# The last four tiles of a second MLP: block products first, transposes between the halves of an output product

## The chip, the cores and the metric

One core of a Trainium2 chip runs the whole program. The metric is device time in microseconds (us), the median of several executions. Engines are written as in the profile: PE is TensorE's matmul (PEld its weight loads), DVE VectorE, ACT ScalarE, POOL GpSimd, and SP the engine that issues the transfers.

## The reference

The program computes attention over 2304 tokens, a first MLP and a second one. The change lies in the second, on the 2304 x 512 input `x`:

```
h    = x @ w_in                                   # 2304 x 1024
sm   = exp(h - max(h)) / (sum(exp(h - max(h))) + 1e-9)
solu = h * sm
ln   = (solu - mean(solu)) / sqrt(var(solu) + 1e-6) * g_ln
out  = ln @ w_out                                 # 2304 x 512
```

## The kernel before

The second MLP works on 18 tiles of 128 tokens (`NTILE`), in 9 pairs (`NPT`). All products are made of three matmuls in place of one: each operand is split into a high part in the matmul's own format and a low part, the rest, and high x high, high x low and low x high are summed in a bank of PSUM.

For a pair, `x @ w_in` is done as seven block products of 128 x 512 by a Strassen-like scheme (`small_product`, L1784; the names are p1, p6, p7, p5, p2, p3, p4, six matmuls each). p2 accumulates on p1 in bank 0, p4 on p7 in bank 2, and p3 on p5 in bank 3. Between p5 and p3, DVE must have read bank 3 (`c22`, L1454): p3 waits for `c_out`. DVE puts the blocks of the pair together in `share` (L1438), `share_low` (L1446), `c22`, `c11` (L1459), `c12` (L1465, needs p3) and `c21` (L1471, needs p4), the last four with a running minimum of the negated values. The buffer `u2` is one of two by pair.

For each tile n then follow: `softmax(n)` on ACT (L1123, the exponential with its sum), on DVE `middle(n)` (L1477, the product with it), `spread(n)` (L1484, statistics) and `moments(n)` (L1490 to L1495), on POOL `power(n)` (L885, the inverse square root), on DVE `scale_ln(n)` (L1501, L1503). Then PE transposes the tile in eight blocks into banks 4 and 5 (`turn_ln(n)`, L1842, called a turn here); ACT copies the high part out (`ln_high(n)`, L1161, two halves) and DVE makes the low part (`ln_low(n)`, L1549, two halves). `turn_ln(n)` waits for `ln_done` of tile n and for both halves of `ln_low(n - 1)`, since the banks are the same. The output product `product(n)` (L1854) is 24 matmuls into bank 6 or 7, twelve for each half of the tile, and each half waits for its half of `ln_low(n)`; its first half also waits until ACT has copied `result(n - 2)` (L1170) out of the bank. SP stores each result (L723).

Each engine runs its instructions in the order in which they are written out, and semaphores alone join the engines. In the order of before, pair p + 1 has its block products while the two tiles of pair p are turned and multiplied: p1, p6, p7 of pair p + 1, turn(2p), p5, product(2p), p2, p3, turn(2p + 1), p4, product(2p + 1). After the last pass of that loop the two tiles of pair 8 remain: turn(16), first half of product(16), turn(17), second half of product(16), product(17).

Of the kernel before, what the change touches and what calls it, by code (L numbers as in the profile page):

```python
# [140 lines left out]
NTILE = TOK // P  # L141

NPT = NTILE // 2
# [142 lines left out]
def attention_moe_moe2_kernel(nc, q_t, k_t, q_n, v_main, v_tail, m_prev, z_prev, beta,  # L286
                              w1_in, w1_out, w2_in, w2_out, g_ln, out):
    with ExitStack() as ctx:
# [265 lines left out]
        def product_at(p, name):  # L554

            return len(PRODUCTS) * p + P_AT[name]
# [362 lines left out]
        def _(act):  # L919
# [169 lines left out]
            def a_high(p, part):  # L1089

                if part == 0:
                    if p >= 2:
                        act.wait_ge(h2_done, product_at(p - 2, "p4"))
                        act.wait_ge(y_added, adds(BALL - 1))
                    elif p == 1:
                        act.wait_ge(g_split, HALL)
                    else:
                        act.wait_ge(x_done, len(PARTS) * NP)
                        act.wait_ge(y_added, adds(b_index(0, 3, KC - 1)))
                b = p % 2  # L1100
                if part == 0:
                    act.activation(a_hi[b][:, 0:2].rearrange("p s k n -> p (s k) n"), y_tile(2 * p, slice(0, KC)), ACT.Copy)\
                        .then_inc(a_hi_done, 1)
                elif part == 1:
                    act.activation(a_hi[b][:, 2], y_tile(2 * p + 1, slice(2, 4)), ACT.Copy).then_inc(a_hi_done, 1)
                else:
                    act.wait_ge(a_summed, 4 * (p + 1))
                    act.activation(a_hi[b][:, 3:7], a_raw[b][:, 3:7], ACT.Copy).then_inc(a_hi_done, 1)

            def keep_p1(p):  # L1110
                act.wait_ge(h2_done, product_at(p, "p1"))
                if p:
                    act.wait_ge(c_out, out_at(p - 1, C21_OUT))
                act.activation(common[:], bank[0], ACT.Copy).then_inc(p1_kept, 1)

            def softmax(n):
                p, par = divmod(n, 2)
                act.wait_ge(c_out, out_at(p, C21_OUT if par else C12_OUT))
                if n == 1:
                    act.wait_ge(yb_done, b3_index(3, 2, 1) + 1)  # L1120
                if n >= 2:
                    act.wait_ge(u_done, n - 1)
                act.activation(e2[par][:], u2[p % 2][:, par], ACT.Exp, bias=st[:, par, 2:3], scale=-1.0,  # L1123
                               accum_out=st[:, par, 3:4]).then_inc(exp2, 1)
# [39 lines left out]
            def result(n):  # L1164

                par = n % 2
                act.wait_ge(o_done, n + 1)
                if n >= 2:
                    act.wait_ge(stored[par], 16 * (n // 2))
                act.activation(o2[:, par], bank[6 + par], ACT.Copy).then_inc(o_out, 1)  # L1170

            for p in range(NPT):
                if p:
                    result(2 * p - 1)
                if p + 1 < NPT:
                    keep_p1(p + 1)
                ln_high(2 * p)
                if p + 2 < NPT:
                    for part in range(3):
                        a_high(p + 2, part)  # L1180
                if p + 1 < NPT:
                    result(2 * p)
                ln_high(2 * p + 1)
                if p + 1 < NPT:
                    softmax(2 * p + 2)
                    softmax(2 * p + 3)
                else:
                    result(2 * p)
            result(NTILE - 1)


        @block.vector
        def _(dve):
# [240 lines left out]
            def share(p):  # L1434

                dve.wait_ge(h2_done, product_at(p, "p6"))
                dve.wait_ge(p1_kept, p + 1)
                dve.tensor_tensor(common[:], bank[1], common[:], ALU.add).then_inc(c_out, 1)  # L1438

            def share_low(p):  # L1440

                dve.wait_ge(h2_done, product_at(p, "p7"))
                dve.wait_ge(c_out, out_at(p, U2_OUT))
                if p >= 2:
                    dve.wait_ge(ln_turned, 2 * (2 * p - 2))
                dve.tensor_tensor(u2[p % 2][:, 1, 512:1024], bank[2], common[:], ALU.add).then_inc(c_out, 1)  # L1446

            def c22(p):
                dve.wait_ge(h2_done, product_at(p, "p5"))
                dve.wait_ge(c_out, out_at(p, W_OUT))  # L1450
                if p == 0:
                    dve.wait_ge(powc_done, 2)
                place = u2[p % 2][:, 1, 512:1024]
                dve.tensor_tensor_reduce(out=place, in0=bank[3], in1=place, scale=-1.0, scalar=LARGE, op0=ALU.add, op1=ALU.min,  # L1454
                                         accum_out=st[:, 1, 13:14]).then_inc(c_out, 1)

            def c11(p):
                dve.wait_ge(h2_done, product_at(p, "p2"))
                dve.tensor_tensor_reduce(out=u2[p % 2][:, 0, 0:512], in0=bank[0], in1=zero[:].to_broadcast([P, 512]), scale=-1.0,  # L1459
                                         scalar=LARGE, op0=ALU.add, op1=ALU.min, accum_out=st[:, 0, 13:14]).then_inc(c_out, 1)  # L1460

            def c12(p):
                dve.wait_ge(h2_done, product_at(p, "p3"))
                dve.wait_ge(c_out, out_at(p, C11_OUT))
                dve.tensor_tensor_reduce(out=u2[p % 2][:, 0, 512:1024], in0=bank[3], in1=common[:], scale=-1.0,  # L1465
                                         scalar=st[:, 0, 13:14], op0=ALU.add, op1=ALU.min, accum_out=st[:, 0, 2:3]).then_inc(c_out, 1)

            def c21(p):
                dve.wait_ge(h2_done, product_at(p, "p4"))
                dve.wait_ge(c_out, out_at(p, C22_OUT))  # L1470
                dve.tensor_tensor_reduce(out=u2[p % 2][:, 1, 0:512], in0=bank[2], in1=common[:], scale=-1.0,  # L1471
                                         scalar=st[:, 1, 13:14], op0=ALU.add, op1=ALU.min, accum_out=st[:, 1, 2:3]).then_inc(c_out, 1)

            def middle(n):
                par, u = n % 2, u2[n // 2 % 2][:, n % 2]
                dve.wait_ge(exp2, n + 1)
                dve.tensor_tensor(u, u, e2[par][:], ALU.mult).then_inc(u_done, 1)  # L1477
                dve.tensor_scalar(st[:, par, 12:13], st[:, par, 3:4], 1e-9, None, ALU.add).then_inc(step2, 1)
# [67 lines left out]
            def ln_low(n):  # L1546
                for i in range(2):
                    dve.wait_ge(lnt_hi_done, 2 * n + i + 1)
                    dve.tensor_tensor(lnt_lo[n % 2][:, 4 * i:4 * i + 4], bank[4 + i].rearrange("p (j c) -> p j c", c=P),  # L1549
                                      lnt_hi[n % 2][:, 4 * i:4 * i + 4].bitcast(F32), ALU.subtract).then_inc(lnt_split, 1)  # L1550

            for p in range(NPT):
                more = p + 1 < NPT
                if p:
                    middle(2 * p + 1)
                spread(2 * p + 1)
                if more:
                    share(p + 1)
                moments(2 * p + 1)
                if more:  # L1560
                    share_low(p + 1)
                ln_low(2 * p)
                scale_ln(2 * p + 1)
                if more:
                    c22(p + 1)
                    c11(p + 1)
                    c12(p + 1)
                ln_low(2 * p + 1)
                if more:
                    c21(p + 1)  # L1570
                    middle(2 * p + 2)
                    spread(2 * p + 2)
                    moments(2 * p + 2)
                    scale_ln(2 * p + 2)


        @block.tensor
        def _(pe):
# [277 lines left out]
                    if part == 1:  # L1856
                        mm.then_inc(o_done, 1)

            for p in range(NPT - 1):
                for name in ("p1", "p6", "p7"):  # L1860
                    small_product(p + 1, name)
                turn_ln(2 * p)
                small_product(p + 1, "p5")
                product(2 * p)
                small_product(p + 1, "p2")
                small_product(p + 1, "p3")
                turn_ln(2 * p + 1)
                small_product(p + 1, "p4")
                product(2 * p + 1)
            n = NTILE - 1  # L1870
            turn_ln(n - 1)
            product(n - 1, (0,))
            turn_ln(n)
            product(n - 1, (1,))
            product(n)


# [37 lines left out]
```

## Time and profile before

| what | value |
|---|---|
| median of 3 runs | 836.93 us (836.72 to 837.5) |
| the profiled execution | 834.85 us, its span 833.1 us |
| PE busy | 802.8 us, 96% of the span |
| DVE busy | 546.6 us, 66% |
| ACT busy | 426.3 us, 51% |
| POOL busy | 417.4 us, 50% |
| last chain, by engine | PE 87%, DVE 7%, POOL 2%, ACT 2% |
| store of one result tile | 256 KB, 2.0 us to landing |

The profile shows one execution. A timeline row has the start in us from the span's beginning, the duration in us, the engine, the line of the kernel, the operation, output <- inputs, and in brackets the idle time ahead of it with what ended it. Ends of matmuls are modelled: in a dense stretch a matmul's record is 0.39 us long, and they start 0.23 us apart. The granted clock (PEclk) is the share of TensorE's full speed.

### The profile page before, as it was taken

To read this page: it belongs to the slowest core of one execution; us is meant where nothing else is said; L and a number is where in the kernel's file an instruction comes from. 1 tells how busy PE (TensorE), PEld (TensorE's weight loads), DVE (VectorE), ACT (ScalarE), POOL (GpSimd) and SP (SyncE) were. 2 spreads that over 40 slices of the span, in tenths; PEclk is the share of its full clock that TensorE was granted. 3 is DMA by queue.
4 is the path that set the end of the run, shared out by engine and by line. 5 is a ranking of instruction groups with operands and counts; after the bars stand their busy time and mean duration, and the time that the engine had idled before them with its cause. 6 is when DMAs were issued, how large, how long until landed. Compare 5 with 4: busy or idle time off the path is not lost.

```text
span 833.1 us, 12926 instructions
## 1 busy us (share of the span) xinstructions
PE 802.8 (96%) x4466; PEld 682.2 (82%) x4466; DVE 546.6 (66%) x1065; ACT 426.3 (51%) x935; POOL 417.4 (50%) x434
## 2 busy tenths in 40 slices
PE   5888899999999999999999999999999999999996
PEld 4666788888878888888888889999998888888885
DVE  6899685696965866876665345435437777666663
ACT  5889676575755645656545235525222333333321
POOL 6899487767654654556354223226144444444200
PEclk8999999999999999999999999999999999999999
DMA  5522357758566355464443464753330000000001
GB/s 162 179 74 73 117 178 254 237 194 269 174 223 213 116 181 170 136 191 149 166 134 133 135 222 153 263 218 127 124 127 1 25 26 27 26 25 26 16 23 38
DMA packets 68495, 110.96 MB, mean 133 GB/s; under 512 B 29136, under 2 KB 40400, under 8 KB 67920
## 3 DMA queue, kind: packets, MB, share of 16 engines
q1 hardware_dynamic: 68128, 110.10, 40.3%
q8 instruction: 36, 0.59, 0.3%
q14 instruction: 27, 0.22, 0.1%
q10 hardware_dynamic: 304, 0.05, 0.0%
HBM read 86.00 MB, written 24.12 MB: 132 GB/s over the span
## 4 chain that ended last, share of the span: by engine, by line
PE 87%; DVE 7%; POOL 2%; ACT 2%; issue 1%; SPq 1%; DMA 1%; POOLq 0%; DVEq 0%; ACTq 0%
PE banks L1697 23%; PE banks L1709 22%; PE banks L1854 11%; PE banks L1784 10%; PE banks L1673 6%; PE banks L1646 5%; PE banks L1596 4%; PE banks L1842 2%; DVE pt_lo L1269 2%; PE banks L1602 1%; DVE neg_max L1251 1%; PE banks L1663 1%; POOL prob L780 1%; DMA q_raw<-in_q_t 1%; ACT prob L933 1%
## 5 line engine op out<-in xcount | busy, mean ns | idle before, releaser
L1709 PE MATMUL banks<-g_hi,wr 128*128 128x512 f32 (+1 forms) x640 | 195.8, 375 | 0.4 <-POOL g_lo L798 0.4
L1697 PE MATMUL banks<-xc_hi,wr 128*128 128x512 f32 x384 | 130.7, 401 | 0.0
L1709 PEld LDWEIGHTS banks<-g_hi,wr 128*128 128x128 f32 x640 | 118.4, 188 | 15.0 <-POOL g_lo L798 0.8
L780 POOL TENSOR_SCALAR prob<-prob,inv_sum,gate_all 128x576 f32<-128x576 f32 (+2 forms) x144 | 107.5, 758 | 39.4 <-DVE inv_sum L1262 39.4
L798 POOL TENSOR_TENSOR g_lo<-gu,g_hi 128x512 fp32r<-128x512 f32 x48 | 63.7, 1328 | 119.0 <-ACT g_hi L982 118.9
L1709 PE MATMUL banks<-g_lo,wr 128*128 128x512 f32 (+1 forms) x320 | 117.5, 367 | 0.0
L940 ACT ACTIVATE pt_hi<-banks 128x512 fp32r<-128x512 f32 x144 | 71.6, 520 | 50.9 <-PE banks L1646 49.4
L1269 DVE TENSOR_TENSOR pt_lo<-banks,pt_hi 128x512 fp32r<-128x512 f32 x144 | 81.7, 585 | 7.4 <-ACT pt_hi L940 6.2
L933 ACT ACTIVATE prob<-banks,neg_max 128x576 f32<-128x576 f32 (+2 forms) x144 | 78.3, 550 | 14.1 <-DVE neg_max L1251 10.1
L1697 PEld LDWEIGHTS banks<-xc_hi,wr 128*128 128x128 f32 x384 | 72.7, 189 | 14.4
L802 POOL TENSOR_TENSOR g_lo<-gu,g_hi 128x384 fp32r<-128x384 f32 x32 | 35.2, 1099 | 85.7 <-ACT g_hi L984 85.7
L1697 PE MATMUL banks<-xc_lo,wr 128*128 128x512 f32 x192 | 74.8, 390 | 0.0
L1646 PE MATMUL banks<-ident,prob 128*128 128x128 f32 x400 | 67.4, 288 | 7.3 <-DVE pt_lo L1269 7.1
L885 POOL TENSOR_TENSOR st<-st 128x1 f32<-128x1 f32 x18 | 9.9, 552 | 115.1 <-DVE st L1495 115.1
L1697 PE MATMUL banks<-x_hi,wr 128*128 128x384 f32 x256 | 65.6, 334 | 0.0
L1709 PEld LDWEIGHTS banks<-g_lo,wr 128*128 128x128 f32 x320 | 60.3, 188 | 6.3
L1303 DVE SCALAR_TENSOR_TENSOR gu<-th,banks 128x512 f32<-128x512 f32 x48 | 32.8, 684 | 48.3 <-ACT th L975 48.3
L1646 PEld LDWEIGHTS banks<-ident,prob 128*128 128x128 f32 x400 | 47.2, 145 | 17.3 <-issue 9.2
L1673 PE MATMUL banks<-pt_hi,vm 128*128 128x320 f32 (+3 forms) x224 | 60.7, 295 | 0.0
L1854 PE MATMUL banks<-w_out_hi,lnt_hi 128*128 128x512 f32 x144 | 57.5, 399 | 2.9 <-DVE lnt_lo L1549 2.9
L1854 PE MATMUL banks<-w_out_hi,lnt_lo 128*128 128x512 f32 x144 | 56.7, 394 | 0.0
L1854 PE MATMUL banks<-w_out_lo,lnt_hi 128*128 128x512 f32 x144 | 56.7, 393 | 0.0
(174 smaller groups left out, 1863.9 us busy)
## 6 DMA issues: line engine op xcount, KB each, us to landing
wr<-split_w SPq DMA_DIRECT2D x96, 512.0 KB, 3.5
split_w<-wr SPq DMA_DIRECT2D x32, 512.0 KB, 4.3
k_raw<-in_k_t SPq DMA_DIRECT2D x16, 288.0 KB, 3.1
out<-o SPq DMA_DIRECT2D x18, 256.0 KB, 2.0
q_raw<-in_q_t SPq DMA_DIRECT2D x16, 256.0 KB, 2.7
vm_raw<-in_v_main SPq DMA_DIRECT2D x16, 256.0 KB, 3.4
wr_raw<-in_w_in SPq DMA_DIRECT2D x16, 256.0 KB, 4.1
wr_raw<-in_w_out SPq DMA_DIRECT2D x16, 256.0 KB, 4.0
```

Of the source, the lines that this page charges most:

```text
L780: pool.tensor_scalar(pr, pr, inv_sum[i % 2][:, columns(t, h)], gate, ALU.mult, ALU.mult).then_inc(prob_done, 1)
L798: pool.tensor_tensor(g_lo[:, n % NG], gu[:, n % 2, 0:CH], g_hi[:, n % NG].bitcast(F32), ALU.subtract)\
L802: pool.tensor_tensor(g3_lo[:, i], gu[:, n % 2, 0:CHL], g3_hi[:, i].bitcast(F32), ALU.subtract)\
L933: act.activation(pr, sc, ACT.Exp, bias=neg_max[i % 2][:, columns(t, h)], scale=1.0, accum_out=row_sum[i % 2][:, columns(t, h), 0]).then_in ...
L940: act.activation(dst, unit_source(bank[turn_bank(i, u)], unit, n), ACT.Copy).then_inc(pt_hi_done, 1)
L1269: dve.tensor_tensor(dst, unit_source(bank[turn_bank(i, u)], unit, n), hi.bitcast(F32), ALU.subtract)\
L1646: mm = pe.transpose(b[:, j * P:(j + 1) * P], a, ident[:])
L1673: mm = pe.matmul(bank[VALUE_BANKS[h]][:, (t - first) * D:(end - first) * D], vm[v_buffer(p)][:, 2 * j + h].rearrange("p s d -> p (s d)"), ...
L1697: mm = pe.matmul(out_bank, w[:, a, k], x[:, k], start=(i == 0), stop=(i == 3 * KC - 1))
L1709: mm = pe.matmul(out_bank, w[:, a, k], g, start=(i == 0), stop=(i == 11))
L1784: mm = pe.matmul(bank[b], y[:, k], w[:, k], start=(k == 0 and n == 0 and name in ("p1", "p6", "p7", "p5")), stop=(k == 1 and n == 2), skip ...
L1854: mm = pe.matmul(bank[6 + n % 2], a[n % 2][:, j], w[:, j], start=(j == 0 and i == 0), stop=(j == NF2 - 1 and i == 2), skip_group_check=True)
```

## The change

The pass of the loop for the last pair but one (tiles 14 and 15, with pair 8's block products) and what follows it are written in another order on three queues.

PE: p1, p6, p7 of pair 8, turn(14), then p5, p2, p3, p4 of pair 8 without a break, then for tiles 14, 15 and 16: first half of the output product, the turn of the next tile, second half; then product(17).

ACT: result(13), the copy of p1 (`keep_p1(8)`), ln_high(14), softmax(16), softmax(17), and then ln_high(15), result(14), ln_high(16), result(15), ln_high(17), result(16), result(17).

DVE: up to c22(8), c11(8), c12(8) as before; ln_low(15) goes from behind c12(8) to behind moments(16). Then scale_ln(16), the whole chain of tile 17 (middle, spread, moments, scale_ln), and ln_low(16) and ln_low(17) last. Before, ln_low(16) lay ahead of scale_ln(17). POOL and SP are the same.

```diff
 # ACT
-            for p in range(NPT):
+            for p in range(NPT - 2):
...
+            n = NTILE - 1
+            result(n - 4)
+            keep_p1(NPT - 1)
+            ln_high(n - 3)
+            softmax(n - 1)
+            softmax(n)
+            for x in (n - 2, n - 1, n):
+                ln_high(x)
+                result(x - 1)
+            result(n)
 # DVE
-            for p in range(NPT):
+            for p in range(NPT - 1):
...
-                ln_low(2 * p + 1)
-                if more:
-                    c21(p + 1)
-                    middle(2 * p + 2)
-                    spread(2 * p + 2)
-                    moments(2 * p + 2)
+                if p + 2 < NPT:
+                    ln_low(2 * p + 1)
+                c21(p + 1)
+                middle(2 * p + 2)
+                spread(2 * p + 2)
+                moments(2 * p + 2)
+                if p + 2 < NPT:
                     scale_ln(2 * p + 2)
+            n = NTILE - 1
+            ln_low(n - 2)
+            scale_ln(n - 1)
+            middle(n)
+            spread(n)
+            moments(n)
+            scale_ln(n)
+            ln_low(n - 1)
+            ln_low(n)
 # PE
-            for p in range(NPT - 1):
+            for p in range(NPT - 2):
...
-            n = NTILE - 1
-            turn_ln(n - 1)
-            product(n - 1, (0,))
-            turn_ln(n)
-            product(n - 1, (1,))
-            product(n)
+            for name in ("p1", "p6", "p7"):
+                small_product(NPT - 1, name)
+            turn_ln(NTILE - 4)
+            for name in ("p5", "p2", "p3", "p4"):
+                small_product(NPT - 1, name)
+            for n in range(NTILE - 4, NTILE - 1):
+                product(n, (0,))
+                turn_ln(n + 1)
+                product(n, (1,))
+            product(NTILE - 1)
```

## Rows read from the trace of the kernel before

**Rows 1.** Windows: stretch, its length, busy time by engine (instructions), clock, DMA.

```profile
480.00:482.00 2.00, 1.64 (x7) 1.04 (x7) 0.00 (x0) 2.00 (x6) 1.22 (x1) 1.00 0.02 8
789.40:811.70 22.30, 22.30 (x107) 18.37 (x106) 14.82 (x35) 6.34 (x11) 1.10 (x2) 1.00 0.07 24
813.30:816.30 3.00, 0.10 (x1) 0.01 (x1) 2.83 (x10) 0.79 (x2) 0.55 (x1) 0.94 0.23 87
816.30:820.60 4.30, 4.28 (x13) 3.42 (x14) 1.41 (x3) 0.00 (x0) 0.00 (x0) 0.65 0.00 0
820.60:829.80 9.20, 9.19 (x45) 7.42 (x43) 1.29 (x2) 1.69 (x3) 0.00 (x0) 1.00 0.08 29
```

**Rows 2.** Timeline of PE from product(15)'s last matmul to tile 17's turn.

```profile
811.48 0.39 PE L1854 MATMUL banks<-w_out_hi,lnt_lo 128*128 128x512 f32 x1
812.31 1.09 PE L1842 MATMUL banks<-ident,u_first 128*128 128x128 f32 x8 [0.44 <-DVE u_first L1503]
816.32 0.77 PE L1854 MATMUL banks<-w_out_hi,lnt_hi 128*128 128x512 f32 x1 [2.92 <-DVE lnt_lo L1549]
...
819.41 0.39 PE L1854 MATMUL banks<-w_out_lo,lnt_hi 128*128 128x512 f32 x1
...
820.57 1.03 PE L1842 MATMUL banks<-ident,u_first 128*128 128x128 f32 x8
```

**Rows 3.** The chain of waits: start, us, what (two of its pieces).

```profile
807.20 1.14 DVE u_first L1477
...
815.58 0.61 DVE lnt_lo L1549
```

**Rows 4.** Timeline of PE: pair 8's p1, turn(14), p5, product(14)'s first matmul.

```profile
789.45 0.39 PE L1784 MATMUL banks<-w_in_hi,a_hi 128*128 128x512 f32 x1
...
793.53 1.03 PE L1842 MATMUL banks<-ident,u_second 128*128 128x128 f32 x8
794.32 0.48 PE L1784 MATMUL banks<-t_hi,a_hi 128*128 128x512 f32 x1
...
795.78 0.39 PE L1854 MATMUL banks<-w_out_hi,lnt_hi 128*128 128x512 f32 x1
```

**Rows 5.** Timeline of DVE: c22(8) and the read of its minimum.

```profile
796.97 0.68 DVE L1454 CUSTOM_DVE_ANT_0 u_first<-banks,u_first 128x512 f32<-128x512 f32 x1
797.58 0.08 DVE L1454 DVE_READ_ACCUMULATOR2_ANT st<- 128x1 f32 x1
```

**Rows 6.** Timeline of DVE: c21(8), middle(16), scale_ln(16), middle(17), ln_low(16).

```profile
806.45 0.74 DVE L1471 CUSTOM_DVE_ANT_0 u_first<-banks,common,st 128x512 f32<-128x512 f32 x1
...
807.12 1.22 DVE L1477 TENSOR_TENSOR u_first<-u_first,e 128x1024 f32<-128x1024 f32 x1
...
811.19 0.21 DVE L1501 TENSOR_SCALAR st<-st 128x1 f32<-128x1 f32 x1 [0.67 <-POOL st L885]
...
812.17 1.22 DVE L1477 TENSOR_TENSOR u_first<-u_first,e 128x1024 f32<-128x1024 f32 x1
...
815.49 1.28 DVE L1549 TENSOR_TENSOR lnt_lo<-banks,lnt_hi 128x512 fp32r<-128x512 f32 x2
```

**Rows 7.** Timeline of ACT: softmax(17), ln_high(17), the last result.

```profile
807.23 1.16 ACT L1123 ACTIVATE e<-u_first,st 128x1024 f32<-128x1024 f32 x1 [0.41 <-DVE st L1471]
808.29 0.18 ACT L1123 ACTIVATION_READ_ACCUMULATOR e<-u_first,st 128x1 f32 x1
...
821.20 1.09 ACT L1161 ACTIVATE lnt_hi<-banks 128x512 fp32r<-128x512 f32 x2 [7.12 <-PE banks L1842]
...
829.83 0.60 ACT L1170 ACTIVATE o<-banks 128x512 f32<-128x512 f32 x1 [4.84 <-PE banks L1854]
```

**Rows 8.** Timeline of PE around a short wait in the first MLP.

```profile
480.52 0.39 PE L1709 MATMUL banks<-g_hi,wr 128*128 128x512 f32 x1
481.27 0.50 PE L1709 MATMUL banks<-g_hi,wr 128*128 128x512 f32 x1 [0.36 <-POOL g_lo L798]
481.61 0.39 PE L1709 MATMUL banks<-g_lo,wr 128*128 128x512 f32 x1
```

More of the change, by code:

```diff
@@ L1170, in result @@
                 act.activation(o2[:, par], bank[6 + par], ACT.Copy).then_inc(o_out, 1)
-            for p in range(NPT):
+            for p in range(NPT - 2):
                 if p:
                     result(2 * p - 1)
-                if p + 1 < NPT:
-                    keep_p1(p + 1)
+                keep_p1(p + 1)
                 ln_high(2 * p)
[L1178 to L1182, printed above, removed]
-                ln_high(2 * p + 1)
[L1184 to L1189, printed above, removed]
+                for part in range(3):
+                    a_high(p + 2, part)
+                result(2 * p)
+                ln_high(2 * p + 1)
+                softmax(2 * p + 2)
+                softmax(2 * p + 3)
+            n = NTILE - 1
[8 more added lines that the diff above has]
+            result(n)
         @block.vector
@@ L1550, in ln_low @@
                                       lnt_hi[n % 2][:, 4 * i:4 * i + 4].bitcast(F32), ALU.subtract).then_inc(lnt_split, 1)
-            for p in range(NPT):
-                more = p + 1 < NPT
+            for p in range(NPT - 1):
                 if p:
@@ L1556, in _ @@
                 spread(2 * p + 1)
-                if more:
-                    share(p + 1)
+                share(p + 1)
                 moments(2 * p + 1)
-                if more:
-                    share_low(p + 1)
+                share_low(p + 1)
                 ln_low(2 * p)
                 scale_ln(2 * p + 1)
[L1564 to L1567, printed above, removed]
-                ln_low(2 * p + 1)
-                if more:
-                    c21(p + 1)
-                    middle(2 * p + 2)
-                    spread(2 * p + 2)
-                    moments(2 * p + 2)
-                    scale_ln(2 * p + 2)
+                c22(p + 1)
+                c11(p + 1)
+                c12(p + 1)
+                if p + 2 < NPT:
[5 more added lines that the diff above has]
+                if p + 2 < NPT:
+                    scale_ln(2 * p + 2)
+            n = NTILE - 1
[7 more added lines that the diff above has]
+            ln_low(n)
         @block.tensor
```

## The prediction, made before the changed kernel ran

> **What bounds the kernel now.** I read the engines' shares first, then the windows of the last 45 us, then TensorE's own timeline there, then the chain of waits, and only then the other engines' timelines. TensorE (PE) bounds the stretch: from 789.40 to 811.70 it is busy 22.30 of 22.30 us at granted clock 1.00 [rows 1]. The end is different. The timeline shows the last matmul of product(15) starting at 811.48, the transposes of tile 16 at 812.31, the first matmul of product(16) only at 816.32 after 2.92 us of waiting, a slow run up to 819.41, and tile 17's transposes at 820.57 [rows 2]. The chain of waits passes through VectorE (DVE) in exactly this stretch: through the middle step of tile 16 and the last split of its transposes [rows 3]. So the work to win is on PE between 811.7 and 820.6 and nowhere else.
>
> Prices of PE's work come from an undisturbed part [rows 4]: 18 matmuls from 789.45 to 793.53 give 4.08/18 = 0.2267 us each; one turn (eight transposes) is 794.32 - 793.53 = 0.79; the six matmuls behind a turn take 795.78 - 794.32 = 1.46, which is 0.10 over 6 x 0.2267 = 1.36.
>
> **What is lost today.** Product(15) ends its slots at 811.48 + 0.23 = 811.71. From there to 820.57 are 8.86 us. The work in them is one turn (0.79) and half a product (12 x 0.2267 = 2.72), so 5.35 are lost: 0.60 before the turn (812.31 - 811.71), 3.22 between it and the first matmul (816.32 - 812.31 - 0.79), and 1.50 because seven matmuls to 819.41 took 3.09 in place of 7 x 0.2267 = 1.59 [rows 2]. The last is the clock at its lower level (1.2 GHz): 0.94 on average in the window in which PE idled and 0.65 in the next, where it worked, then 1.00 [rows 1].
>
> **The change, part by part.** No instruction is added or removed on any engine: 42 matmuls of pair 8, 96 of four output products, four turns, the same copies and stores. What moves is the order from 795.78 on; up to p5 of pair 8 all queues are as before, since p1, p6, p7, turn(14), p5 already stood in this order, and DVE's and ScalarE's (ACT's) queues are the same up to c22(8) and ln_high(14).
>
> Step 1, PE: p2, p3, p4 come directly behind p5. p2 takes the slots 795.78 to 797.14. p3 accumulates into the bank that c22(8) still has to read, and it waits for c22. Before, product(14) lay between and covered that. c22(8) starts at 796.97 and its last record ends at 797.66 [rows 5]; nothing ahead of it has moved, so it comes no earlier. DVE's handover to ACT costs about 0.04 (806.45 + 0.74 = 807.19 [rows 6], 807.23 [rows 7]). So p3 starts at 797.70 and the new wait costs 0.56. Bounds: a similar short wait in the first MLP moved the third matmul from a due 480.52 + 3 x 0.2267 = 481.20 to 481.61, a loss of 0.41 [rows 8], with the matmul's recorded wait 0.36. The handover and a first weight load that cannot be hidden may add; I allow 0.4 to 0.9 and take 0.56. Behind p3 in PE's queue stand p4 and product(14); who waits for them is DVE's c12 and c21, and through these the softmaxes, so the whole of pair 8 moves with this start.
>
> Step 2, PE from p3's start S = 797.70, with no further wait: p3 and p4 2.72, first half of product(14) 2.72, turn(15) 0.79, second half 2.82 (0.10 for the turn ahead), first half of 15 2.72, turn(16) 0.79, 2.82, first half of 16 2.72, turn(17) 0.79, 2.82, product(17) 5.44: in all 27.15, end at 824.85. In the same measure the old end is 820.57 + 0.79 + 2.82 + 5.44 = 829.62, and ACT's last copy starts 0.21 behind it, at 829.83 [rows 7]. One more turn than before has a matmul directly behind it, +0.10. By terms: 5.35 lost today, minus 0.56, minus 0.10: gain 4.7. The direct difference is 4.78, since the old stretch runs 0.08 over the pace.
>
> Step 3, DVE must be in time, as the old loss was its lateness. From S: p3's sixth matmul starts at 798.83, is done 0.40 later; c12 takes 0.75 as c21 does [rows 6], to 800.00; softmax(16) takes 1.24 on ACT (807.23 to 808.29 + 0.18 [rows 7]), to 801.28. c21 waits for p4 and has passed at 801.29, so middle(16) starts at about 801.32. Prices on DVE [rows 6]: middle to the split that follows the moments 815.49 - 812.17 = 3.32; middle to scale 811.19 - 807.12 = 4.07, GpSimd's power in it; scale 812.17 - 811.19 = 0.98; a split of both halves 1.28, its first half 0.64. So ln_low(15) begins at 804.64, scale_ln(16) at 805.92, middle(17) at 806.90, scale_ln(17) at 810.97, ln_low(16) at 811.95, and its first half is there at 812.59. PE wants these in this order: ln_low(15)'s first half (805.28) at S + 9.05 = 806.75; tile 16 scaled (806.90) at S + 11.77 = 809.47; ln_low(16)'s first half at S + 15.38 = 813.08. The last has only 0.4 to 0.5 us of cover, the others 1.5 to 2.6. Every term here hangs on S, so a longer wait at p3 does not eat this cover; only a slower DVE does.
>
> Step 4, ACT: ln_high(15) now stands behind softmax(17), which waits for c21. That ends about 801.33 + 1.24 = 802.6; the turn's first half reaches ACT 0.63 after the turn starts (821.20 [rows 7] - 820.57 [rows 2]), here at 803.14 + 0.63 = 803.8. 1.2 us to spare, cost nothing; without it ln_low(15) has 1.5 more. result(14) comes behind ln_high(15) and is wanted by product(16), six us later: nothing. Copies and stores now come every six us in the same order, SP and GpSimd pass no one: nothing, also not below nothing, since the last store follows product(17) as before. The way from ACT's last copy to the end (833.1 - 829.83 = 3.27) and the 1.75 outside the span stay.
>
> **Against the time.** The profiled execution took 834.85, so 830.15 after; the median of the runs is 836.93, 2.08 above the profiled one, and less 4.7 it is 832.2. That is the forecast.
>
> **The clock and the turns.** Turns lie between matmuls all through the second MLP, and both windows with two turns or one among dense matmuls show 1.00 [rows 1]. The Trainium skill (TensorE: Matmul & The Clock Gate, Part 4: PE-mode transpose) says that the full clock does not engage for transposes. By it three turns set into products would be a risk that the rows do not show; the sum by the rows is a gain of 4.7, and by the rule it is the last rival below.
>
> **Rivals.**
> (a) p3's wait costs next to nothing, because c22 is granted earlier than its last record: gain up to 5.25, 831.7. For it: the loss of 0.41 in [rows 8]. Against: c22's main record alone ends 0.5 after the slot.
> (b) The gap is not gone but moves ahead of product(16): DVE's chain of two tiles in a row is 1 to 3 us slower than my sum. Price: the lateness less 0.45, so 0.5 to 2.5, and with PE idle over 2 us perhaps the 1.5 of a slow clock again: 832.7 to 836.2. For it: the cover is only 0.45, and the chain has some twenty handovers. Against: every duration was taken from the same end of the kernel, with GpSimd nearly as idle as it will be.
> (c) The order does not do what it says: DVE, not the order, is the bound, and PE loses about what it lost. 836 to 838. Against: c21 now comes 5.8 us earlier (800.62 for 806.45) and 12 us of matmuls lie over the chain.
> (d) Slower: the clock falls. At p3's wait and at each of the three turns inside products PE falls to the lower level for a stretch like that of [rows 2], 1.50 each: 4 x 1.50 = 6.0 against 4.7, so 838.2. It decides from the fourth stretch on; one alone leaves 833.7. Against: PE stayed at 1.00 in the window 480 to 482 around a recorded wait of 0.36 [rows 1, 8], and after turn(17).
>
> **Numbers.** Chances: forecast 0.78 (832.2, own range 831.6 to 833.0), (a) 0.07, (b) 0.09, (c) 0.03, (d) 0.03. About 0.2%, 1.7 us, is what a measurement of this kernel can tell from no change. Faster: 0.78 + 0.07 + 0.08, the slowest end of (b) being within the bound, 0.93; same 0.04; slower 0.03. The range 831.2 to 834.2 takes in (a), the bound of 0.9 at p3, one slow stretch of clock and the milder half of (b), and half a us for the spread of the runs (836.72 to 837.5).
>
> **What the new profile would show.** PE: a wait of about half a us ahead of p3, named to DVE's c22; none over 0.2 us behind it; clock 1.00 to the end; 31.1 us from the start of pair 8's p1 to the turn of tile 17 shrinking to about 26.4, and some 35.4 from p1 to the end of product(17) where it was 40.2. A wait ahead of product(16)'s first matmul named to lnt_lo would be (b); PEclk under 1.00 among the turns would be (d). The prediction is wrong if PE still waits over a us behind p3, or if the time is above 834.2.

## The result and the profile after

The changed kernel took 832.31 us (median of 5) against 836.89 for the kernel before: 4.58 us less, ratio 0.9943 with a 95% interval of 0.9926 to 0.9960. The forecast was 832.2, a gain of 4.7.

The two profiles do not show this in their spans: both are 833.1 us long, as the profiled execution of the changed kernel (834.93) was the slowest of its five. What can be compared is the tail, by which I mean the time from the first matmul of pair 8's p1 to the start of ACT's last copy. Nothing ahead of it was changed. Before, it was 829.83 - 789.45 = 40.38 us [rows 4, 7]; after, 829.91 - 794.08 = 35.83, so 4.55 less. Pair 8's p1 started 4.63 us later in this execution; e1 and e2 below ask why.

Windows of the changed kernel, in the columns of [rows 1]: from p1 to the wait ahead of p3, around this wait, from there to the turn of tile 17, and product(17).

```profile
794.00:801.80 7.80, 7.80 (x40) 6.32 (x38) 7.32 (x16) 2.29 (x4) 0.55 (x1) 1.00 0.09 34
801.80:802.60 0.80, 0.39 (x2) 0.25 (x2) 0.80 (x3) 0.00 (x0) 0.00 (x0) 1.00 0.00 0
802.60:820.60 18.00, 18.00 (x88) 14.98 (x88) 12.52 (x30) 5.86 (x10) 1.10 (x2) 1.00 0.08 30
820.60:829.80 9.20, 9.20 (x45) 7.45 (x43) 1.29 (x2) 1.69 (x3) 0.00 (x0) 1.00 0.08 29
```

PE is busy throughout but for one short wait, and the granted clock is 1.00 to the end; the window at 0.65 of [rows 1] is gone. The view of waits, for PE in this stretch (line waited for: us in total, times, longest), has one line, where [rows 2] had waits of 0.44 and 2.92:

```profile
PE banks L1797 <- DVE st L1459: 0.4, 1, 0.4
```

L1459 is c22, L1797 the small products, L1855 the turns and L1867 the output products in the changed kernel's numbering. PE's timeline, answering to [rows 2, 4]: p1's first matmul, p2's last, p3's first two, product(14)'s first, the turn of tile 16, product(16)'s first, the turn of tile 17.

```profile
794.08 0.39 PE L1797 MATMUL banks<-w_in_hi,a_hi 128*128 128x512 f32 x1
...
801.55 0.39 PE L1797 MATMUL banks<-w_in_hi,a_lo 128*128 128x512 f32 x1
802.35 0.50 PE L1797 MATMUL banks<-w_in_hi,a_hi 128*128 128x512 f32 x1 [0.41 <-DVE st L1459]
802.69 0.39 PE L1797 MATMUL banks<-w_in_lo,a_hi 128*128 128x512 f32 x1
...
805.21 0.39 PE L1867 MATMUL banks<-w_out_hi,lnt_hi 128*128 128x512 f32 x1
...
814.30 1.03 PE L1855 MATMUL banks<-ident,u_first 128*128 128x128 f32 x8
...
817.91 0.39 PE L1867 MATMUL banks<-w_out_hi,lnt_hi 128*128 128x512 f32 x1
...
820.64 1.04 PE L1855 MATMUL banks<-ident,u_first 128*128 128x128 f32 x8
```

From p2's last matmul to p3's second are 802.69 - 801.55 = 1.14 us, where 2 x 0.2267 = 0.45 were due: the wait costs 0.69, and by product(14)'s first matmul 0.71 (805.21 - 801.55 - 13 x 0.2267), though the row names only 0.41 as idle.

DVE's timeline, answering to [rows 5, 6]: scale_ln(15)'s main instruction, c22(8) with its read, c21(8), middle(16), middle(17), scale_ln(17), ln_low(16).

```profile
800.88 0.81 DVE L1508 TENSOR_SCALAR u_second<-u_second,st 128x1024 f32<-128x1024 f32 x1
801.61 0.68 DVE L1459 CUSTOM_DVE_ANT_0 u_first<-banks,u_first 128x512 f32<-128x512 f32 x1
802.22 0.08 DVE L1459 DVE_READ_ACCUMULATOR2_ANT st<- 128x1 f32 x1
...
805.41 0.75 DVE L1476 CUSTOM_DVE_ANT_0 u_first<-banks,common,st 128x512 f32<-128x512 f32 x1 [0.60 <-PE banks L1797]
...
806.12 1.23 DVE L1482 TENSOR_TENSOR u_first<-u_first,e 128x1024 f32<-128x1024 f32 x1
...
811.61 1.22 DVE L1482 TENSOR_TENSOR u_first<-u_first,e 128x1024 f32<-128x1024 f32 x1
...
815.69 0.21 DVE L1506 TENSOR_SCALAR st<-st 128x1 f32<-128x1 f32 x1 [0.66 <-POOL st L885]
...
816.67 1.28 DVE L1554 TENSOR_TENSOR lnt_lo<-banks,lnt_hi 128x512 fp32r<-128x512 f32 x2
```

The first half of ln_low(16) is there at 816.67 + 0.64 = 817.31, and product(16) wants it at 817.91: 0.6 us to spare.

ACT's timeline, answering to [rows 7]: the end of softmax(17), ln_high(15), the last result.

```profile
807.26 0.19 ACT L1123 ACTIVATION_READ_ACCUMULATOR e<-u_first,st 128x1 f32 x1
808.57 1.09 ACT L1161 ACTIVATE lnt_hi<-banks 128x512 fp32r<-128x512 f32 x2 [1.13 <-PE banks L1855]
...
829.91 0.60 ACT L1170 ACTIVATE o<-banks 128x512 f32<-128x512 f32 x1 [4.84 <-PE banks L1867]
```

### The profile page after: what moved, and what is told of

Same layout as the page of the kernel before. It is cut to its first block, busy times and chain, and to the rows that moved or that the text cites. A ratio compares the mean times of both kernels' runs of the same rounds, so it can differ in the third digit from the quotient of the medians.

```text
span 833.1 us, 12926 instructions
## 1 busy us (share of the span) xinstructions
PE 803.8 (96%) x4466; PEld 683.2 (82%) x4466; DVE 548.4 (66%) x1065; ACT 426.9 (51%) x935; POOL 417.6 (50%) x434
## 4 chain that ended last, share of the span: by engine, by line
PE 88%; DVE 7%; POOL 2%; ACT 2%; issue 1%; DMA 0%; ACTq 0%; POOLq 0%
PE banks L1710 23%; PE banks L1722 22%; PE banks L1867 12%; PE banks L1797 10%; PE banks L1686 6%; PE banks L1659 5%; PE banks L1609 4%; PE banks L1855 2%; DVE pt_lo L1274 2%; PE banks L1615 2%; PE banks L1676 1%; DVE neg_max L1256 1%; POOL prob L780 1%; DVE k_hi L1214 1%; DVE phi L1223 1%
## 5 line engine op out<-in xcount | busy, mean ns | idle before, releaser
L1867 PE MATMUL banks<-w_out_hi,lnt_hi 128*128 128x512 f32 x144 | 56.9, 395 | 0.0
L1686 PE MATMUL banks<-pt_lo,vm 128*128 128x320 f32 (+3 forms) x224 | 56.7, 298 | 0.0
L1867 PE MATMUL banks<-w_out_hi,lnt_lo 128*128 128x512 f32 x144 | 56.2, 391 | 0.0
```

The lines of the kernel that those rows point to most:

```text
L1686: mm = pe.matmul(bank[VALUE_BANKS[h]][:, (t - first) * D:(end - first) * D], vm[v_buffer(p)][:, 2 * j + h].rearrange("p s d -> p (s d)"), ...
L1867: mm = pe.matmul(bank[6 + n % 2], a[n % 2][:, j], w[:, j], start=(j == 0 and i == 0), stop=(j == NF2 - 1 and i == 2), skip_group_check=True)
```

## Experiments

Each is the whole program with the edit shown. "Tail" is as above; the same tails in the expectations can differ by 0.01 us, by rounding. Kernels that were timed together share the runs of the kernel before. "..." in a diff stands for lines left out.

**Once more, the kernel before (e1) and the changed one (e2), unedited.**

> The kernel before, unchanged, once more. The tail (first matmul of pair 8's p1 to the start of ACT's last copy) was 40.38 us in its profile and 35.83 in the changed kernel's, 4.55 less, while p1 itself started at 789.45 there and at 794.08 here, 4.63 later, so that both profiles have a span of 833.1. Theory A: the start of p1 varies from one execution to the next by several us in either kernel, by what happens in the first 100 us, and has nothing to do with the change: tail 40.3 to 40.5 again, p1 anywhere from 786 to 795, and the profiled times of this kernel spread by some us. Rival: the changed program delays its own beginning (another layout of the instructions): p1 within 1 us of 789.5 in every profile of this kernel.

> The changed kernel, unchanged, once more. Theory A: tail 35.7 to 35.9 again, p1's start anywhere from 786 to 795, timed 4 to 5 us under the kernel before (ratio about 0.9945). Rival (the change delays its own beginning): p1 again 4 us and more behind that of the kernel before, and the gain in time is under 2 us.

Measured: the kernel before 835.83 (12 runs, 833.56 to 837.51), p1 at 789.60, tail 38.95. The changed kernel 830.60 (6 runs), p1 at 789.94, tail 35.83; its ratio to the kernel before (836.77, 29 runs) is 0.9928 (0.9913 to 0.9943), 6.2 us. The 12 runs of e1 are runs of the kernel before as well and lie 0.9 us under those 29, which shows what two medians of one kernel can differ by. The late p1 of the first profile does not belong to the change: in the second, p1 starts where the kernel before has it. Over all 14 profiles of this study, which have the same order of instructions up to p1, it started between 789.2 and 794.1, on average at 790.5 in the six with the old order of block products and at 790.6 in the eight with the new one.

The traces show where this spread arises. One of DVE's additions in the attention stage, in the first profile of the kernel before and then of the changed one:

```profile
113.55 0.86 DVE L1278 TENSOR_TENSOR x_t<-banks,x_half 64x256 f32<-64x256 f32 x2
118.10 0.86 DVE L1283 TENSOR_TENSOR x_t<-banks,x_half 64x256 f32<-64x256 f32 x2
```

Of the 4.63 us, 4.55 are there already, and from this row to p1 all 14 profiles take between 675.8 and 676.0 us. So p1's start is settled in the first 120 us, long before any code that the change touches.

The tail of the kernel before missed what was expected (40.3 to 40.5), and it is the more telling number: 38.95 in place of 40.38. First p1 and ACT's last copy, then the windows of e1 around the gap and behind it:

```profile
789.60 0.39 PE L1784 MATMUL banks<-w_in_hi,a_hi 128*128 128x512 f32 x1
...
828.55 0.60 ACT L1170 ACTIVATE o<-banks 128x512 f32<-128x512 f32 x1 [4.84 <-PE banks L1854]
```

```profile
812.50:816.40 3.90, 1.07 (x8) 0.83 (x8) 3.73 (x10) 1.29 (x3) 0.55 (x1) 1.00 0.18 67
816.40:820.80 4.40, 4.31 (x23) 3.73 (x24) 1.70 (x4) 0.86 (x2) 0.00 (x0) 1.00 0.00 0
```

and its PE timeline there, to be read beside [rows 2]:

```profile
812.48 1.09 PE L1842 MATMUL banks<-ident,u_first 128*128 128x128 f32 x8 [0.41 <-DVE u_first L1503]
816.49 0.47 PE L1854 MATMUL banks<-w_out_hi,lnt_hi 128*128 128x512 f32 x1 [2.92 <-DVE lnt_lo L1549]
816.79 0.40 PE L1854 MATMUL banks<-w_out_lo,lnt_hi 128*128 128x512 f32 x1
```

The wait is the same to a hundredth, 2.92 us, but the clock stayed at 1.00 and the matmuls behind it ran at full pace. The 1.50 of slow matmuls in the sum of what was lost is a thing that happens in some executions and not in others.

**Block products early, output products whole (e3).**

```diff
 # PE
-                product(n, (0,))
-                turn_ln(n + 1)
-                product(n, (1,))
+                product(n)
+                turn_ln(n + 1)
...
 # ACT
-                ln_high(x)
-                result(x - 1)
+                result(x - 1)
+                ln_high(x)
```

> The block products of pair 8 early as in the change, but the output products whole, with each turn behind the product of the tile ahead. Theory: the turn's way over ACT and DVE (0.63 to ACT, 0.6 there, 0.6 on DVE) has no matmul over it beyond the turn's own 0.79, so PE waits about 1.2 us behind each of the turns 15, 16 and 17: tail 35.8 + 3.6 = 39.4, a gain of only 1.0 over before; the clock stays at 1.00, as 1.2 us of waiting is short. Rival: the early block products are all of the gain and the order of the turns is worth nothing: tail 36 to 36.5. Second rival: the waits also bring the clock down once or more, 1.5 us each: tail 41 and over, slower than before.

Measured: tail 39.88, 4.05 over the changed kernel; 835.40 us, ratio to before 0.9990 (0.9978 to 1.0003). PE's timeline has the three turns, each with the first matmul behind it:

```profile
806.46 1.04 PE L1855 MATMUL banks<-ident,u_second 128*128 128x128 f32 x8
808.62 0.47 PE L1867 MATMUL banks<-w_out_hi,lnt_hi 128*128 128x512 f32 x1 [1.12 <-DVE lnt_lo L1554]
814.15 1.03 PE L1855 MATMUL banks<-ident,u_first 128*128 128x128 f32 x8
816.30 0.47 PE L1867 MATMUL banks<-w_out_hi,lnt_hi 128*128 128x512 f32 x1 [1.12 <-DVE lnt_lo L1554]
821.85 1.04 PE L1855 MATMUL banks<-ident,u_first 128*128 128x128 f32 x8
824.01 0.47 PE L1867 MATMUL banks<-w_out_hi,lnt_hi 128*128 128x512 f32 x1 [1.12 <-DVE lnt_lo L1554]
```

Each turn takes 2.16 us to the next matmul in place of 0.79: 1.37 lost three times, as the theory said in kind and slightly more in size. Both rivals fall: the tail is not 36, and the clock stayed up.

```profile
789.90:829.70 39.80, 36.03 (x171) 29.01 (x169) 21.97 (x49) 9.50 (x17) 1.64 (x3) 1.00 0.07 27
```

**Turns between halves, block products where they were (e4).**

```diff
 # PE: the loop's last product in halves, turn(16) between them
-                product(2 * p + 1)
+                product(2 * p + 1, (0, 1) if p + 2 < NPT else (0,))
             n = NTILE - 1
             turn_ln(n - 1)
+            product(n - 2, (1,))
             product(n - 1, (0,))
...
 # ACT, its lines left out: result(15) behind ln_high(16)
```

> The block products in the order of before, but the turn of tile 16 set between the halves of product(15) (that of 17 lies between the halves of 16 already). Theory: DVE's chain of tile 16 still ends at about 22.8 us behind p1, so PE waits there with half a product in hand: a wait of about 3.3 us ahead of turn(16), and one of about 0.3 ahead of product(16): tail 38.8 if the clock stays, 40.3 if it falls once as before. Rival: setting the turns between halves is what makes the gain: tail about 36. With the theory for this run and for the one with whole products, either part alone gives 1 to 1.5 us and both together 4.55.

Measured: tail 40.15; 836.66 us, ratio 0.9994 (0.9983 to 1.0005). PE waits 814.18 - 810.63 - 0.23 = 3.32 us ahead of turn(16) for scale_ln(16), and this time the clock fell:

```profile
810.63 0.39 PE L1856 MATMUL banks<-w_out_hi,lnt_lo 128*128 128x512 f32 x1
814.18 1.76 PE L1844 MATMUL banks<-ident,u_first 128*128 128x128 f32 x8 [3.15 <-DVE u_first L1505]
815.59 0.78 PE L1856 MATMUL banks<-w_out_hi,lnt_hi 128*128 128x512 f32 x1
```

```profile
814.20:818.50 4.30, 4.30 (x16) 3.73 (x17) 4.13 (x10) 1.20 (x2) 0.55 (x1) 0.60 0.00 0
```

That is the second of the two numbers expected (40.3). The small wait that was expected ahead of product(16) did not come; the wait ahead of turn(16) is PE's only one in this tail. That either part alone gives 1 to 1.5 us is not borne out: the medians of e3 and e4 are 1.4 and 0.1 us under that of the kernel before, and both intervals take in no change. Together they give all of it. The early block products put matmuls over DVE's chain, and the halves put matmuls over the way of each turn. Whichever is missing leaves its own gap open.

**c22 ahead of scale_ln(15) (e5).**

```diff
                 ln_low(2 * p)
-                scale_ln(2 * p + 1)
+                if p + 2 < NPT:
+                    scale_ln(2 * p + 1)
                 c22(p + 1)
+                if p + 2 == NPT:
+                    scale_ln(2 * p + 1)
```

> The changed kernel with c22(8) moved ahead of scale_ln(15) on DVE. Theory: p3 waits for c22 only since scale_ln(15), which nobody needs for 6 us, stands ahead of it; without that c22 ends about 0.4 us before p3's slot, the wait of 0.41 (with what follows it, 0.71 of PE's time) is gone, and the tail falls from 35.83 to 35.1; in the timed median 0.7 us, less than the runs' spread. Rival: the wait only moves on, to c12 or to the split ahead of product(16), and the tail stays at 35.6 to 35.9.

Measured: tail 35.12, 0.71 less, and PE has no wait at all in it. DVE's timeline: c22(8) ends at 797.94, then scale_ln(15).

```profile
797.25 0.68 DVE L1459 CUSTOM_DVE_ANT_0 u_first<-banks,u_first 128x512 f32<-128x512 f32 x1
797.86 0.08 DVE L1459 DVE_READ_ACCUMULATOR2_ANT st<- 128x1 f32 x1
797.86 0.21 DVE L1506 TENSOR_SCALAR st<-st 128x1 f32<-128x1 f32 x1
```

p3's first matmul follows p2's last at the normal pace:

```profile
798.16 0.39 PE L1800 MATMUL banks<-w_in_hi,a_lo 128*128 128x512 f32 x1
798.39 0.39 PE L1800 MATMUL banks<-w_in_hi,a_hi 128*128 128x512 f32 x1
```

The timed median is 830.57, ratio 0.9925 (0.9911 to 0.9938). Against the changed kernel's own medians (832.31, 830.60 and 831.87) the 0.7 is not told from no change: here the tail of one profile shows it, not the time.

**A dose on DVE's chain, with the splits in the order of the change (e6) and swapped (e7).** A dose is work added on purpose, to find by how much DVE may be late before PE waits for it. The four added instructions wait for scale_ln(16) and then follow one another by a semaphore, which the diff leaves out, and compute nothing that is used. Each of the two kernels ran once, so what follows are readings of one trace each.

```diff
             scale_ln(n - 1)
+            for x in range(4):
+                dve.tensor_tensor(common[:], u2[0][:, 0, 0:512], u2[0][:, 0, 512:1024], ALU.subtract)
             middle(n)
...
 # e7 alone
+            ln_low(n - 1)
             scale_ln(n)
-            ln_low(n - 1)
```

> The changed kernel with four more instructions on DVE (each 128 x 512, about 0.6 us, their results used by nobody) between scale_ln(16) and middle(17), some 2.5 us in all. Theory: the only place where DVE's chain is near PE is the first half of ln_low(16) ahead of product(16), with 0.5 us to spare: PE waits there for the dose less 0.5, about 2.0 us, named to lnt_lo, and the tail is 37.8 (39.3 if the clock falls with it). Rivals: DVE has far more cover than the sum says: tail 35.8; or none: tail 38.3 and a wait of 2.5.

> The same dose, but ln_low(16) ahead of scale_ln(17) on DVE. Theory: ln_low(16) then comes as soon as moments(17) is through, without POOL's power and scale_ln(17), 1.7 us earlier, while turn(17) that needs scale_ln(17) has 1 us in hand: the wait ahead of product(16) shrinks from 2.0 to about 0.3, tail 36.1. Rival: scale_ln(17) is then late in its place and PE waits ahead of turn(17): tail still 37 to 38.

Measured: the dose sets middle(17) back by 2.90 us (it starts at 809.66; without a dose it starts 0.73 behind scale_ln(16)'s main instruction, which here would be 806.76). In e6 PE then waits ahead of product(16):

```profile
812.84 0.39 PE L1873 MATMUL banks<-w_out_hi,lnt_lo 128*128 128x512 f32 x1
815.54 0.47 PE L1873 MATMUL banks<-w_out_hi,lnt_hi 128*128 128x512 f32 x1 [2.32 <-DVE lnt_lo L1555]
```

The matmul due at 813.07 came at 815.54, 2.47 late, so the cover was 2.90 - 2.47 = 0.43 us; the prediction had 0.4 to 0.5. The tail is 39.99: 35.83 + 2.47, and the rest (1.7) is again the clock, which fell about a us behind the end of the wait:

```profile
815.50:820.80 5.30, 5.26 (x21) 4.27 (x21) 0.49 (x1) 0.19 (x1) 0.00 (x0) 0.68 0.01 4
```

With the split ahead of scale_ln(17), the same dose costs 0.87: tail 36.70, the one wait behind p3 being

```profile
PE banks L1873 <- DVE lnt_lo L1555: 0.6, 1, 0.6
```

and the clock stayed up. Against its own expectation (0.3 for a dose of 2.5) it is in line, the dose being 0.4 larger. So the order of the change leaves the chain close to the edge without need.

**Both edits without a dose (e8).**

> c22(8) ahead of scale_ln(15) and ln_low(16) ahead of scale_ln(17), no dose. Theory: the first gives 0.7, the second nothing in time, only cover: tail 35.1, as with the first alone. Rival: both move work on DVE towards each other and open a wait somewhere behind: tail over 35.4.

Measured: tail 35.12, no wait of PE in it; 830.33 us (6 runs), ratio to before 0.9929 (0.9916 to 0.9943). It is the version I would keep: e5's tail with the cover that e7 showed. By the timing it is not told from the changed kernel.

**The gap of before filled with idle matmuls (e9), and two more profiles of the kernel before (e10, e11).** The 15 matmuls of e9 write a bank that nobody reads any more; the diff leaves out the definition of `fill(m)`, m such matmuls, and PE's wait for c21(8) ahead of the first.

```diff
             n = NTILE - 1
...
+            fill(2)
             turn_ln(n - 1)
+            fill(13)
             product(n - 1, (0,))
```

> The kernel before with 15 more matmuls on PE, two ahead of turn(16) and thirteen behind it, into a bank that nobody reads any more; PE's waits there are filled with work that counts for nothing, and no order is changed. In the first profile of the kernel before the clock fell to the lower level behind that gap (0.65 in the window behind it) and the tail was 40.38; in the second the same gap and the same waits were there, the clock stayed at 1.00, and the tail was 38.94. Theory: a part of the gain is the clock that the gap sometimes brings down; with the gap filled it never falls: tail 38.9 in the profile, window behind the gap 1.00, and the timed median 0.7 to 1.5 us under the kernel before. Rival: the clock falls as often, filled or not: tail 40.4 as often, median as before.

> The kernel before, a third profile. Theory: the waits in its end are the same to 0.1 us (0.6 ahead of turn(16), 3.2 behind it), and the clock behind them either falls (tail 40.4, or up to 41 if the whole fall lies over matmuls) or does not (tail 38.9). The timed gain of the second comparison, 6.2 us, is more than 4.55 and asks for a tail that is longer still in most executions, or for a later p1. Rival: tail 40.4 always, and the second profile was an exception.

> The kernel before, a fourth profile, for the same question: tail 38.9 or 40.4 to 41, p1's start between 789 and 795.

Measured: e9's tail is 38.95, PE has no wait in it, and the window behind the filled gap is at full clock:

```profile
816.50:820.80 4.30, 4.30 (x24) 3.61 (x24) 1.59 (x4) 0.74 (x2) 0.00 (x0) 1.00 0.00 0
```

Its median is 835.05 (12 runs) against 836.63, ratio 0.9987 (0.9975 to 1.0000): 1.6 us, at the edge of what can be told when two medians of the kernel before differ by 0.9. The two profiles of the kernel before have tails of 40.42 and 40.48, both with the fall, and p1 at 790.75 and 792.16. The window behind the gap in e10:

```profile
817.60:821.90 4.30, 4.25 (x12) 3.38 (x13) 1.43 (x3) 0.00 (x0) 0.00 (x0) 0.64 0.00 0
```

So three of four profiles of the kernel before have the fall and one has not; the rival that the second was no more than an exception is not excluded by four. That the clock alone makes the difference of 1.4 to 1.5 us between these tails is shown by e1, which has the same wait of 2.92 us and full pace behind it. That filling the gap keeps the clock up is less sure: e9 has one profile, and one in four is at full clock without the filling.

**The changed kernel a third time (e12).**

> The changed kernel a third time, for the size of the gain alone. Four profiles of the kernel before have tails of 40.38, 38.94, 40.41 and 40.47, two of the changed kernel 35.82 and 35.83: with a fall of the clock in most executions of the former the tail gives 4.2 us on average (3.1 without a fall, 4.6 with one). Theory: tail 35.8 again, timed gain 4 to 5.5 us. Rival: something besides the tail is gained as well, and the timed gain is 6 us again.

Measured: tail 35.85, 831.87 us against 836.77, ratio 0.9943 (0.9928 to 0.9958), 4.9 us. The theory holds; the rival's 6 us were not met again.

## Why the prediction was right, point by point

- The forecast of 832.2 rested on the gap at tile 16, and the gap is gone: no wait of PE behind p3, clock 1.00 to the end. The tail fell by 4.55 where 4.7 was said, and from p1 to the turn of tile 17 PE took 820.64 - 794.08 = 26.56 us where about 26.4 was named. e3 and e4 show that each part of the change is needed for this.
- Step 1, the new wait at p3, is the term that was mis-sized: 0.71 against 0.56, inside its bounds; the 0.15 accounts for the difference between 4.7 and 4.55. It was DVE's c22, as named, and c22 had not moved: it ended at 802.30, 0.52 behind p3's slot at 801.78, the distance that the prediction had. What I left out is that the first matmul behind such a wait starts 0.34 ahead of the second in place of 0.23. It stood in [rows 8], which I misread: the matmul at 481.61 is the second behind 480.52 and not the third. Counted rightly, it was due at 480.97 and came 0.64 late, so the lower bound of 0.4 was none, and the nearest row gave nearly the measured 0.71. e5 takes the wait away and gets 0.71 back. What the step overlooked is why c22 was late: scale_ln(15), which no engine needed until its turn at 807.94, stood ahead of it on DVE, so the price could have been avoided. Rival (a), built on that reading, fell: c22 was waited for to its last record.
- Step 2, PE's pace: from product(14)'s first matmul to ACT's last copy are 829.91 - 805.21 = 24.70; the sum had 27.15 - 2.72 + 0.21 = 24.64. (Its direct difference, 829.62 - 824.85, is 4.77 and not 4.78.)
- Step 3, DVE in time: product(16) had 0.6 us by the records and 0.43 by the dose, predicted 0.4 to 0.5. Rival (b) named the right place and did not come about; e6 shows its price when it does.
- Step 4, ACT: ln_high(15) started 0.63 behind its turn (turn 807.94, copy 808.57), with softmax(17) through 1.12 before. Nothing, as said.
- Rival (c), that DVE and not the order binds, holds for the block order of before: e4 keeps DVE's chain where it was and gains nothing. Rival (d) fell: with a short wait and three turns among the products the clock stayed at 1.00 in all three profiles of the changed kernel. The Trainium skill (TensorE: Matmul & The Clock Gate, Part 4: PE-mode transpose) says that the full clock does not engage for transposes. These traces do not agree with it for turns of 0.79 us among dense matmuls, as the windows 802.60:820.60 and 820.60:829.80 above show.
- One term was right by chance. The sum counted 1.50 of slow clock as lost in every execution; it was in three of four profiles. Without it the tail's gain is 38.95 - 35.83 = 3.1. With three falls in four the tail gives 4.2 us on average; the three timed gains are 4.6, 6.2 and 4.9. Their intervals (3.3 to 6.2, 4.8 to 7.3 and 3.5 to 6.0 us) overlap, and against the 12 runs of e1 the second gain is 5.2, so the 6.2 is not told from the others. p1's start alone spreads over 4.9 us in the 14 profiles; what moves it in the first 120 us was not tried.

## What to carry to other kernels

Where a chain on another engine ends the kernel, start the chain earlier and keep whole pieces of the bound engine's work (here PE's output products) back to lay over it; and where each step of that engine needs a short way over two others, split the work ahead of it so that half lies over that way. Each alone only moved the gap here. Compare two profiles over the stretch that the change can touch, not by their spans: here the spans were equal while the stretch was 4.55 us shorter, because the first 120 us had taken that much longer.

## What the runs showed of the hardware

In the tails of the 14 profiles, a wait of PE of 2.3 to 3.2 us was followed by the lower clock in five cases of six: in three of the four with 2.92 us (kernel before), after 3.15 us (e4), and after 2.32 us (e6), there about a us after matmuls had begun again. In the eight profiles without such a wait the clock stayed at 1.00, among them e3 with three waits of 1.12 us and whole products between. What decides in the one case of six is not shown. One fall cost 1.4 to 1.7 us, with matmuls 0.43 us apart where 0.23 is normal. In the one profile with the gap filled by matmuls whose results nobody uses, the clock stayed up (e9).

A short wait cost PE more than the row names as idle: 0.41 us named, 0.71 us lost at p3, the second matmul following the first after 0.34 us in place of 0.23.
